# A third score buffer for the first fifteen tiles, and another order of weight preparation, in an attention plus two feed-forward networks kernel

**Profiler page.** The page is one execution under the profiler, slowest core; times in us unless marked ns, Lnnn a source line. Parts: engine busy times, 40 slices in busy tenths (PEclk is TensorE's granted clock), DMA queues, the critical chain, the costliest instruction groups (busy, mean ns, idle before and its releaser), DMA issues.

```text
span 1187.0 us, 18509 instructions
## 1 busy us (share of the span) xinstructions
PE 1139.0 (96%) x6648; PEld 1034.7 (87%) x6648; DVE 703.3 (59%) x1471; ACT 559.3 (47%) x1083; POOL 299.7 (25%) x346
## 2 busy tenths in 40 slices
PE   4799999999899999999999998999999999999998
PEld 3677777776699999999999998999999999999997
DVE  5888888888599788878787896322121121211211
ACT  4788888888655444444454555322121121211211
POOL 4888888887200000000000033710000000000000
PEclk9999999999999999999999999999999999999999
DMA  5333432321422000000000022410000000000000
GB/s 141 81 83 72 103 94 72 93 63 65 136 68 65 11 1 1 0 0 0 0 0 0 10 63 62 117 36 27 1 19 8 0 27 0 0 26 0 27 1 27
DMA packets 32044, 47.45 MB, mean 40 GB/s; under 512 B 5872, under 2 KB 15088, under 8 KB 31984
## 3 DMA queue, kind: packets, MB, share of 16 engines
q1 hardware_dynamic: 31504, 46.09, 14.4%
q10 hardware_dynamic: 480, 0.59, 0.2%
HBM read 41.94 MB, written 4.72 MB: 39 GB/s over the span
## 4 chain that ended last, share of the span: by engine, by line
PE 79%; DVE 9%; POOL 5%; issue 4%; ACT 2%; DMA 0%; SPq 0%; DVEq 0%; POOLq 0%; ACTq 0%
PE YB L334 5%; PE YB L336 5%; PE YB L335 5%; PE HB L336 5%; PE HB L334 5%; PE HB L335 5%; PE AB L334 4%; PE OB L402 4%; PE OB L401 4%; PE BB L336 4%; PE AB L335 4%; PE AB L336 4%; PE BB L335 4%; PE BB L334 4%; PE OB L400 4%
## 5 line engine op out<-in xcount | busy, mean ns | idle before, releaser
L886 DVE TENSOR_TENSOR bc<-AB,bc 128x384 f32<-128x384 f32 x72 | 40.1, 557 | 264.7 <-ACT bc L692 264.7
L915 POOL TENSOR_TENSOR W<-stage,W 128x512 fp32r<-128x512 f32 x39 | 54.5, 1417 | 426.6 <-ACT W L482 426.6
L692 ACT ACTIVATE bc<-BB 128x384 f32<-128x384 f32 x72 | 35.3, 490 | 262.9 <-PE BB L336 259.9
L334 PE MATMUL YB<-g_hi,W 128*128 128x384 f32 x384 | 131.8, 343 | 8.2 <-DVE g_lo L806 6.0
L335 PE MATMUL YB<-g_lo,W 128*128 128x384 f32 x384 | 131.1, 342 | 0.0
L336 PE MATMUL YB<-g_hi,W 128*128 128x384 f32 x384 | 131.0, 341 | 0.0
L334 PE MATMUL HB<-x_hi,W 128*128 128x384 f32 x384 | 129.8, 338 | 0.0
L335 PE MATMUL HB<-x_lo,W 128*128 128x384 f32 x384 | 129.5, 337 | 0.0
L336 PE MATMUL HB<-x_hi,W 128*128 128x384 f32 x384 | 129.5, 337 | 0.0
L726 DVE TENSOR_REDUCE nmax<-S 128x1 f32<-128x576 f32 x144 | 108.5, 753 | 32.3 <-PE S L232 17.4
L494 ACT ACTIVATE e_sb<-S,nmax 128x576 f32<-128x576 f32 x144 | 105.2, 741 | 22.3 <-DVE nmax L726 18.9
(11 more groups left out here) (86 smaller groups left out, 2652.8 us busy)
## 6 DMA issues: line engine op xcount, KB each, us to landing
stage<-w SPq DMA_DIRECT2D x68, 256.0 KB, 2.7
qk_raw<-qkT SPq DMA_DIRECT2D x32, 288.0 KB, 3.9
v_sb<-v SPq DMA_DIRECT2D x16, 320.0 KB, 2.9
out<-xT SPq DMA_DIRECT2D x18, 256.0 KB, 2.6
qk_raw<-qkT SPq DMA_DIRECT2D x30, 144.0 KB, 3.4
qk_raw<-qkT SPq DMA_DIRECT2D x30, 128.0 KB, 3.8
qk_raw<-qkT SPq DMA_DIRECT2D x30, 16.0 KB, 3.5
qk_raw<-qkT ACTq DMA_DIRECT2D x2, 144.0 KB, 5.6
```

The lines of the kernel that those rows point to most:

```text
L334: pe.matmul(o, w_hi, m_hi, start=first, stop=False)
L915: pool.tensor_tensor(w_slot(at, 1), stage[stage_of[q]][:], w_slot(at, 0).bitcast(f32), ALU.subtract).then_inc(s_wlo, 1)
```

**Old kernel.**

| What | Before |
|---|---|
| profiled execution, its span | 1189.23 us, 1187.0 us |
| TensorE, VectorE, ScalarE, GpSimd busy | 1139.0, 703.3, 559.3, 299.7 us |
| granted clock, 325-330 and 330-340 us | 0.55 and 0.89 |
| granted clock, 388-392 and 392-396 us | 0.79 and 0.78 |
| granted clock, 720-725 and 725-730 us | 0.98 and 0.68 |

**Task.**

```python
scores = q @ k.T / sqrt(64)                       # 4 batches x 8 heads, 576 x 576
scores = where(scores >= max - tau, scores, -1e9)
attn = exp(scores - max); attn /= attn.sum() + 1e-9
x = attn @ v                                      # gathered to 2304 tokens x 512
h = x @ w_in                                      # 512 -> 2048
x = (h * tanh(softplus(h))) @ w_out               # 2048 -> 512
out = ((x @ w_a) * (x @ w_b)) @ moe2_w_out        # 512 -> 1536 -> 512
```

**Change tried.** The first fifteen tiles take their buffer in turn from S[0], S[1] and XO; the first values step of all then waits until those fifteen masks are done. ScalarE does the first block's logarithm and exponential, and the second block's first exponential, before the weight pieces 14 and on and before it copies the last XO. The pieces made ahead of the second block are 20 instead of 16, the last six of them in the first block, on VectorE ahead of that block's g_lo. In the last chunk of the first network six pieces of the second are made, in every second block, where twelve were made, one in each of the last twelve blocks; the others follow in the first chunk of the second network, three in each block as before.

```diff
--- before.py
+++ after.py
@@ -13,6 +13,7 @@
 TILES = 9
 GROUPS = 11
 PIECES = 5
+START = 15
 KB = 2 * SEQ // P
 MIXED = SEQ // P
 HALF = SEQ // 2
@@ -122,6 +123,10 @@
                 return [(0, HALF, LEFT)]
             return [(0, HALF - LEFT, LEFT + HALF), (HALF - LEFT, HALF, 0)]
 
+        def scores_in(n):
+
+            return [S[0], S[1], XO][n % 3] if n < START else S[(n + 1) % 2]
+
         def tile_out(p, t):
 
             if t == 4:
@@ -136,7 +141,7 @@
         stage_of = [q % (4 if q < FEW else 2) for q in range(NW1 + NW2)]
         ORDER1 = [0, 2, 4, 6] + [n for f in range(4, NF1) for n in (2 * (f - 4) + 1, 2 * f)] + [2 * f + 1 for f in range(NF1 - 4, NF1)]
         PLACE1 = [ORDER1.index(n) for n in range(NW1)]
-        BY_POOL, AHEAD1, AHEAD2 = 3, 16, 12
+        BY_POOL, AHEAD1, AHEAD2 = 3, 20, 6
 
         def x_chunk(c):
 
@@ -212,12 +217,14 @@
                     pe.wait_ge(s_lo, 4 * p)
                 elif t == 4:
                     pe.wait_ge(s_lo, 4 * p + 2)
-                if n > 1:
+                if n > START:
                     pe.wait_ge(s_mask, n - 1)
+                elif n > 2:
+                    pe.wait_ge(s_mask, n - 2)
                 q, khi, klo = q_t[p % 2], k_hi[p % 2], k_lo[p % 2]
                 if t == 4:
                     for half in range(2):
-                        o = S[n % 2][:, half, :]
+                        o = scores_in(n)[:, half, :]
                         for h in range(2):
                             z = q[:, 4 * P:5 * P] if h == 0 else q[:, 5 * P:6 * P]
                             for a, b, k0 in tail_of(h, half):
@@ -227,7 +234,7 @@
                     h, b = t // 5, t - 5 * (t // 5)
                     q0 = P * b + h * (BQ + LEFT)
                     for half in range(2):
-                        o, cols = S[n % 2][:, half, 0:HALF], slice(half * HALF, (half + 1) * HALF)
+                        o, cols = scores_in(n)[:, half, 0:HALF], slice(half * HALF, (half + 1) * HALF)
                         pe.matmul(o, q[:, q0:q0 + P], khi[:, h, cols], start=True, stop=False)
                         last = pe.matmul(o, q[:, q0:q0 + P], klo[:, h, cols], start=False, stop=True)
                 last.then_inc(s_S, 1)
@@ -263,6 +270,8 @@
                     pe.wait_ge(s_v[p % 2], 16 * (p // 2 + 1))
                     if p:
                         pe.wait_ge(s_x, p)
+                    else:
+                        pe.wait_ge(s_mask, START)
                 pe.wait_ge(s_ev, GROUPS * p + (8 + j if j < 4 else 7))
                 for half in range(2):
                     cols = slice(half * HALF, (half + 1) * HALF)
@@ -491,7 +500,7 @@
                 act.wait_ge(s_max, n + 1)
                 if n > 1:
                     act.wait_ge(s_mask, n - 1)
-                act.activation(e_sb[n % 2][:].rearrange("p (a s) -> p a s", a=2), S[n % 2][:, :, 0:HALF],
+                act.activation(e_sb[n % 2][:].rearrange("p (a s) -> p a s", a=2), scores_in(n)[:, :, 0:HALF],
                                ACT.Exp, bias=nmax[:, n % 2:n % 2 + 1]).then_inc(s_exp, 1)
 
             def split_hi(p, w, h):
@@ -633,10 +642,6 @@
                 weight_hi(7 + i)
             for i in range(7, GROUPS):
                 evacuate(p, i)
-            for q in range(14, AHEAD1):
-                weight_hi(q)
-            x_out(p)
-
             def g_hi_of(F, f, first):
                 act.wait_ge(s_g, F + 2)
                 if f > 3 or not first:
@@ -663,10 +668,15 @@
                         g_hi_of(F, f, first)
                         if not last:
                             exp_h(F + 1, 0)
+                    if f == 0 and first:
+                        for q in range(14, AHEAD1):
+                            weight_hi(q)
+                        x_out(PAIRS - 1)
                     if first:
-                        weight_hi(AHEAD1 + f)
-                    if last and f >= NF1 - AHEAD2:
-                        weight_hi(NW1 + f - NF1 + AHEAD2)
+                        if f and AHEAD1 + f - 1 < NW1:
+                            weight_hi(AHEAD1 + f - 1)
+                    if last and f >= NF1 - 2 * AHEAD2 and f % 2 == 0:
+                        weight_hi(NW1 + (f - NF1) // 2 + AHEAD2)
                     if f == NF1 - 2:
                         x_hi_of(0 if last else c + 1)
 
@@ -723,7 +733,7 @@
                     return
                 n = TILES * p + t
                 dve.wait_ge(s_S, n + 1)
-                dve.tensor_reduce(nmax[:, n % 2:n % 2 + 1], S[n % 2][:, :, 0:HALF], AX.XY, ALU.max,
+                dve.tensor_reduce(nmax[:, n % 2:n % 2 + 1], scores_in(n)[:, :, 0:HALF], AX.XY, ALU.max,
                                   negate=True).then_inc(s_max, 1)
 
             def threshold(p, t):
@@ -747,7 +757,7 @@
                     dve.wait_ge(s_T, GROUPS * (p - 1))
                 dve.scalar_tensor_tensor(
                     out=tile_out(p, t).rearrange("p (a s) -> p a s", a=2),
-                    in0=S[n % 2][:, :, 0:HALF], scalar=thr[:, n % 2:n % 2 + 1],
+                    in0=scores_in(n)[:, :, 0:HALF], scalar=thr[:, n % 2:n % 2 + 1],
                     in1=e_sb[n % 2][:].rearrange("p (a s) -> p a s", a=2),
                     op0=ALU.is_ge, op1=ALU.mult, accum_out=ssum[:, p % 2, t:t + 1]).then_inc(s_mask, 1)
 
@@ -848,9 +858,12 @@
                     dve.tensor_tensor(m_g[:], m_hn[:], m_e[:], ALU.mult).then_inc(s_g, 1)
                     if f < NF1 - 1:
                         hn_of(F + 1, f + 1)
+                    if first and f == 0:
+                        for q in range(14, AHEAD1):
+                            weight_lo(q)
                     g_lo_of(F, f)
-                    if first:
-                        weight_lo(AHEAD1 + f)
+                    if first and f and AHEAD1 + f - 1 < NW1:
+                        weight_lo(AHEAD1 + f - 1)
                     if f == NF1 - 2:
                         x_lo_of(0 if last else c + 1, c + 1)
                 if not last:
@@ -870,7 +883,7 @@
             guard_u(0)
             n_of(0, 0)
             hn_of(0, 0)
-            for q in range(11, AHEAD1):
+            for q in range(11, 14):
                 weight_lo(q)
             ff1_chunk(0, True, False)
             with dve.Fori(1, NCH - 1) as c:
```

**Predicted.** From about 45 us on TensorE was taken to set the pace (1139.0 us busy of 1187.0), so its idle time and lower clock count. Sum: 1187.8 - 6 + 0.9 - 3.8 - 4.5 = 1174.4, say 1174 us, range 1168 to 1180.

**Outcome.** The edit saved 0.88% of the run time.

The changed kernel takes 1176.59 us (median of 4 runs, 1175.79 to 1179.35) against 1187.82 us: a ratio of 0.9912, 95% interval 0.9894 to 0.9929, or 10.5 us less (8.4 to 12.6). The profiled executions, one of each, lie further apart: 1175.79 us with a span of 1173.5 us after, 1189.23 us before.

What follows compares the result with a forecast made beforehand.

Steps and rivals of the forecast that it cites:

- The fill: First fifteen score tiles: the third buffer lets TensorE score one tile ahead, ending some 7 us of waits; 6 us gained.
- The start of the feed-forward: First feed-forward block: gate begins 5 us earlier, but six weight pieces precede the first g_lo; 0.9 us lost.
- The end of the first chunk: Last YB weights of the first chunk: pieces three blocks earlier end waits of 0.33 and 1.83 us; about 3.8 us gained.
- The clock part: Behind the late last YB weight: granted clock of 0.79 and 0.78 costs 1.7 us, counted as gained.
- The last chunk: First network's last chunk: half as many GpSimd pieces remove TensorE's waits of 2.05 and 1.07 us and 1.7 us clock; 4.5 us.
- The feared stall of the second network: Slower case: fill's gain lost, first g_lo held back 5 us, moved pieces stalling second network; about 1191 us, chance 0.02.

**Why the prediction was right, term by term.**

The changed kernel is faster because three waits of TensorE were taken away, each in another place: two buffers in the fill (5.5 us with the third buffer alone), GpSimd's pieces beside VectorE in the last chunk of the first network (5.6 us with those alone), and weights that came late at the end of that network's first chunk (1.7 us with only the new start order and the twenty pieces, after what that start loses). The last of these is the least certain: by the times alone it is 3.4 us less to 0.1 more, though in the traces the waits are gone. The three alone add up to 12.8 us; the whole is 10.5 us less, with an interval of 8.4 to 12.6 us, and each part has one of about 1.7 us to either side. Whether the parts overlap a little can't be told from that. The forecast was 1174 us and the measured time is 1176.59 us.

*The fill: 6 us predicted from some 7 us of single waits of VectorE for scores in the first fifteen tiles.* Right in cause and size, the size in part by luck. (The prediction counts six waits of about 0.68 us; the trace has five, of 0.58 to 0.68 us, and one of 0.15 us, beside those of 1.92 and 1.68 us: 7.05 us together.) With the third buffer alone the kernel took 1181.34 us against 1187.19 us, 5.5 us less (3.8 to 7.1), and the gain passes through the whole attention stage: the last group of XO products starts at 313.30 us, where five kernels with two buffers have 317.99 to 319.63 us. It passes because TensorE sets the pace behind the fill: between 40 and 290 us it waits 8.0 us in all in the changed kernel. What the prediction did not name is the return to two buffers: VectorE is 7.8 us ahead at the row maximum of tile 14 (34.07 us instead of 41.87 us), but TensorE then waits 1.95 us for a mask before tile 16, VectorE waits 0.68, 0.81 and 0.54 us for scores on tiles 16 to 18, and at tile 18 5.3 us are left. With that one wait made less strict the changed kernel took 1175.86 us, a difference that the runs can't tell from none: TensorE then waited 1.27 us for ScalarE at the next transposes.

*The start of the feed-forward: 0.9 us lost, since the gate begins 5 us earlier but six weight pieces stand ahead of the first g_lo.* (g_lo is the low part of a block's gated values, which the YB products need.) Right in size and cause; the low clock behind that wait, taken as unchanged, was not the same from trace to trace (last section). The wait of TensorE for the first g_lo rose from 2.92 us to 3.75 us in the changed kernel and to 3.87 us with only the new start order and twenty pieces. Two things of opposite sign stand behind this. With the early softplus but only sixteen pieces ahead the wait is 0.47 us, and the first YB product follows the last XO group after 5.91 us instead of 8.36 us; in the changed kernel, with twenty pieces, it is 9.18 us. The softplus gains 2.45 us, and the pieces ahead of g_lo, the last two of which wait 3.81 us for their loads, take more than that back.

*The end of the first chunk: 3.8 us gained, of which 2.16 us are waits and 1.7 us the lower clock behind them.* The waits went as predicted: none is left, and the stretch from the first YB to the first copy out is 62.67 to 62.82 us in the three kernels with twenty pieces, 5.25 us less in the changed kernel than in the trace of before. The clock part was the mis-sized term, and the step behind it was to charge the granted clock of one execution as a fixed price. Five kernels with the first chunk's weights as before need 64.06 to 68.07 us for this stretch, with a wait of 1.82 or 1.83 us for the last weight in all of them. The granted clock in the slice that holds the first products behind that wait is 0.66 in the kernel before, and it stays at 1.00 in a kernel that changed only the pieces of the last chunk, after a wait of the same length. So the clock gives back something in some executions and nothing in others, and the stretch holds the clock behind the first g_lo as well. With the net of start and chunk end put at 2.9 us (3.8 less 0.9), the kernel with only the new start order and twenty pieces measured 1.7 us less (3.4 less to 0.1 more), and 1.26 us of that (2.16 less 0.9) are accounted for by waits.

*The last chunk: 4.5 us gained, since GpSimd's pieces make one operation of VectorE take 1.65 us instead of 0.55 us.* Right in size within the intervals, and the cause is shown: with all twelve pieces left in place and their low parts made by VectorE, that operation took 0.55 us in every block, TensorE did not wait, and the kernel took 4.9 us less (3.1 to 6.6), although VectorE had twelve operations of 0.69 us more. Halving the pieces gave 5.6 us (3.8 to 7.2), the last stretch of the trace 4.5 us. But 1.7 us of the forecast are again the low clock of one execution: with only the new start order and twenty pieces, the last chunk has the code of before and nearly the same two waits (1.04 and 2.02 us for 1.07 and 2.05 us), but the granted clock stayed at 1.00 behind them, and the last stretch took 784.58 us instead of 786.32 us. Against that execution halving the pieces gives 2.8 us. The feared stall of the second network, where the moved pieces are made, did not come: TensorE waits for none of them.

The timeline of the kernel before shows how the two engines meet. GpSimd:

```profile
716.67 1.56 POOL L915 TENSOR_TENSOR W<-stage,W 128x512 fp32r<-128x512 f32 x1 [2.84 <-ACT W L482]
```

It runs to 718.23 us. VectorE's operation starts at 717.00 us, takes 1.65 us and ends at 718.65 us, 0.42 us behind GpSimd's end: as if it did most of its work, 0.55 us when alone, once GpSimd is through. The Trainium skill's page "SBUF — State Buffer" (section "SBUF: two separate sides") says that VectorE and GpSimd share one pair of ports, which the one that starts first holds for its whole instruction while the other blocks, and that a VectorE operation with two SBUF inputs is concerned when GpSimd reads SBUF. The trace agrees: both inputs of this operation are in SBUF, GpSimd's inputs too, GpSimd started 0.33 us earlier, and the operation lost 1.1 us.

**What to carry to other kernels.**

When one engine sets the pace, add up its single waits, and follow each back to what ended it: the waits here gave three gains and a loss, and measured alone the parts came within 1.2 us of the forecasts (5.5 us for 6, 1.7 us for 2.9, 5.6 us for 4.5), with intervals of about 1.7 us to either side. Don't add the low clock that one trace shows behind a wait as a fixed price: the same code paid it in one execution and not in the next. Work made ahead must not stand in front of the first result that the slow engine waits for; four more pieces there took 3.2 to 3.4 us and ate the gain of an earlier start. No run tried to have both, only two pieces ahead of the first g_lo and the later pieces still soon enough for the chunk's end. Where an operation of VectorE is three times as long in some blocks as in others, ask what GpSimd does at that moment; giving VectorE the extra work can be the faster choice, as it was here.

**What the runs showed of the hardware.**

The lower clock of TensorE behind a wait was not the same from run to run. Behind the wait of 2.92 us before the first YB product the granted clock was 0.55 (325 to 330 us) in the kernel before and 1.00 in a kernel that changed only the pieces of the last chunk, in which the wait ended at 327.97 us (stretch; us; PE, PEld, DVE, ACT, POOL busy; granted clock):

```profile
325.00:330.00 5.00, 2.08 (x13) 2.06 (x13) 4.90 (x11) 2.61 (x6) 0.00 (x0) 1.00 0.06 12
```

The first chunk's stretch with equal code took 64.06 to 68.07 us. The kernel before itself ranged from 1184.24 to 1190.56 us over 27 runs on one chip. What decides whether the clock falls stays open.
